# A delta-rule recurrence in steps of 64 tokens of two batches instead of 128 tokens of one

## The edit

A step is now 64 tokens of two batches: partitions 0 to 63 hold one batch, 64 to 127 another. There are still 24 steps. Even steps treat one pair of batches and odd steps the other, so a step's state comes from two steps before. The matrices are 64x64 with five levels. Each product becomes two, one on each half of the partitions. High and low parts, which were stacked along 128 contraction rows, become separate products. `level_z` and its followers work on 256 columns of all heads where it was 512. The identity product that began `level_tt` is replaced by ones kept in `zt`. Some evictions change engine: `stack_q` is on VectorE, `y_out` on ScalarE, `scaled_v` on GpSimd. The query has one scale per token instead of one per head. Levels of step g+2, the preparation of g+3 and g+4 and the solution of g and g+1 share one slot, and the steps are unrolled instead of looped. The attention result is stored by step and loaded in two halves for each batch.

```diff
+    C = P // 2
-    LEVELS = 6
+    LEVELS = 5
...
-                    mm(bank[:, j * P:(j + 1) * P], stk[i][:, 0, h, :], rhs, start=(j == 0), stop=False)
-                    x = mm(bank[:, j * P:(j + 1) * P], stk[i][:, 1, h, :], rhs, start=False, stop=(j == 3))
...
+            halves = [slice(half * C, half * C + C) for half in range(2)]
+            PARTS = ((0, 0), (0, 1), (1, 0))
+            def gram(n, bank, right):
+                dst, left = by_head(bank), stk_k[n % W]
+                for h in range(H):
+                    for a, b in PARTS:
+                        for r in halves:
+                            x = mm(dst[r, h, :], left[r, a, h, :], right[r, b, h, :],
+                                   start=(h == 0 and a + b == 0), stop=(h == H - 1 and a == 1))
...
             def level_z
...
                 for h in range(H):
-                    x = mm(dst[:, h], ahi[i][:, 0, h, :], src[:, h], start=(h == 0), stop=(h == H - 1))
+                    for r in halves:
+                        x = mm(dst[r, h], ahi_k[n % W][r, h, :], src[r, h], start=(h == 0), stop=(h == H - 1))
...
             def level_tt
...
-                mm(dst, ident16[:, :], src, start=True, stop=False)
                 for h in range(H):
-                    x = mm(dst[:, h], zt[lv][:, h, :], src[:, h], start=False, stop=(h == H - 1))
+                    for r in halves:
+                        x = mm(dst[r, h], zt[lv][r, h, :], src[r, h], start=(h == 0), stop=(h == H - 1))
...
+            def with_state(n, bank, left, stop):
+                hi, lo = s_hi[(n - 2) % 4], s_lo[(n - 2) % 4]
                 for h in range(H):
-                    mm(head(bank, h), stk[i][:, a, h, :], head(s_hi, h), start=(h == 0), stop=False)
-                    x = mm(head(bank, h), stk[i][:, a, h, :], head(s_lo, h), start=False,
-                           stop=(a == 0 and h == H - 1))
+                    for a, s in ((0, hi), (0, lo), (1, hi)):
+                        for r in halves:
+                            x = mm(head(bank, h)[r], left[r, a, h, :], head(s, h)[r],
+                                   start=(h == 0 and a == 0 and s is hi), stop=(stop and h == H - 1 and a == 1))
...
         @block.tensor
+            def emit(g):
+                do(transposes_q, g + 3)
+                do(from_state, g + 1)
+                do(level_z, g + 2, 1, (4, g + 1))
+                do(gram_k, g + 3)
+                do(level_tt, g + 1, 4, (0, g + 2))
+                do(level_t, g + 2, 1, (0, g + 2))
+                do(gram_q, g + 3)
+                do(level_z, g + 2, 2, (1, g + 2))
+                do(level_tt, g + 2, 1, (4, g + 1))
+                do(new_state, g)
+                do(level_tt, g + 2, 2, (1, g + 2))
+                do(level_t, g + 2, 2, (1, g + 2))
+                do(first_solution, g + 1)
+                do(query_state, g)
+                do(level_z, g + 2, 3, (2, g + 2))
+                do(residual, g + 1)
+                do(pair_transposes, g + 3)
+                do(level_t, g + 2, 3, (2, g + 2))
+                do(outputs, g)
+                do(level_tt, g + 2, 3, (2, g + 2))
+                do(level_z, g + 3, 0, (3, g + 2))
+                do(level_z, g + 2, 4, (0, g + 3))
+                do(correction, g + 1)
+                do(transposes_k, g + 4)
+                do(level_t, g + 3, 0, (3, g + 2))
+                do(level_tt, g + 3, 0, (3, g + 2))
...
+            for g in range(FIRST, LAST):
+                emit(g)
...
         @block.vector
+            def emit(g):
+                do(t_evict, g + 2, 0)
+                do(largest_q, g + 4)
+                do(stack_q, g + 3)
+                do(sums, g + 4)
+                do(z_evict, g + 2, 1)
+                do(masked_k, g + 3)
+                do(right_side, g + 1)
+                do(norm, g + 4)
+                do(z_evict, g + 2, 2)
+                do(masked_q, g + 3)
+                do(state_sum, g)
+                do(t_evict, g + 2, 2)
+                do(pairs, g + 3)
+                do(z_evict, g + 2, 3)
+                do(q_low, g + 4)
+                do(residual_of, g + 1)
+                do(state_lo, g)
+                do(z_evict, g + 3, 0)
+                do(z_evict, g + 2, 4)
+                do(solution, g + 1)
```

More of the change, by code:

```diff
@@ L84, in sba, with ring @@
             return stage_a.enter_context(nc.sbuf_tensor(name, shape, dt))
+        def ring(name, size, shape, dt):
+            return [sba(f"{name}{i}", shape, dt) for i in range(size)]
         def end_a(region):
@@ L108, in inverse_buffers @@
[L108 to L115, removed]
+        upper = const[:, P:P + C]
+        pair = const[:, P + C:P + 2 * C]
+        eye = const[:, P + 2 * C:P + 3 * C]
+        z_mask = [const[:, P + 3 * C + C // 2 * i:P + 3 * C + C // 2 * (i + 1)] for i in range(LEVELS)]
@@ L116, in delta_mix_mlp @@
+        wk = ring("wk", W, [P, H, C], F32)
+        wq = ring("wq", W, [P, H, C], F32)
+        ahi_k = ring("ahi_k", W, [P, H, C], F16)
+        alo_k = ring("alo_k", W, [P, H, C], F16)
+        tri = ring("tri", W, [P, H, C], F16)
+        trit = ring("trit", W, [P, H, C], F16)
+        zt = ring("zt", LEVELS, [P, H, C], F16)
+        beta_mask = ring("beta_mask", 2, [P, H, C], F32)
+        vraw = ring("vraw", VR, [P, HD], F32)
         vs_t = sba("vs_t", [P, HD], F32)
@@ L245, in delta_mix_mlp @@
         stage_b2.close()
-        kq_in = [sem(f"kq_in{i}") for i in range(RING)]
-        v_ld = [sem(f"v_ld{i}") for i in range(RING)]
-        b_ld = [sem(f"b_ld{i}") for i in range(NCH)]
+        kq_in = [sem(f"kq_in{i}") for i in range(KQ)]
+        v_ld = [sem(f"v_ld{i}") for i in range(VR)]
+        b_ld = sem("b_ld")
         const_ld = sem("const_ld")
@@ L260, in delta_mix_mlp @@
         pads = sem("pads")
-        ZEROS = NCH + 2 + LEVELS
+        NPADS = NK + 2 + LEVELS + 1
         ksq_ok = sem("ksq_ok")
-        sums_ok = sem("sums_ok")
-        sqrt_ok = sem("sqrt_ok")
+        maxq_ok = sem("maxq_ok")
+        sumk_ok = sem("sumk_ok")
+        sqk_ok = sem("sqk_ok")
         norm_ok = sem("norm_ok")
+        rnorm_ok = sem("rnorm_ok")
         knq_ok = sem("knq_ok")
[L267 to L270, removed]
-        bmask_ok = sem("bmask_ok")
[L272 to L287, removed]
+        khi_ok = sem("khi_ok")
+        klo_ok = sem("klo_ok")
+        qhi_ok = sem("qhi_ok")
+        qlo_ok = sem("qlo_ok")
+        trk_mm = sem("trk_mm")
+        trq_mm = sem("trq_mm")
+        stkk_ok = sem("stkk_ok")
+        stkq_ok = sem("stkq_ok")
+        bmask_ok = sem("bmask_ok")
+        gk_mm = sem("gk_mm")
+        gq_mm = sem("gq_mm")
+        wk_ok = sem("wk_ok")
+        wq_ok = sem("wq_ok")
+        ahk_ok = sem("ahk_ok")
+        alk_ok = sem("alk_ok")
+        ahq_ok = sem("ahq_ok")
+        alq_ok = sem("alq_ok")
+        pair_ok = sem("pair_ok")
+        tp_mm = sem("tp_mm")
+        tri_ok = sem("tri_ok")
+        T_BY_SCALAR = (1, 3)
+        z_mm = [sem(f"z_mm{i}") for i in range(LEVELS)]
+        z_sb = [sem(f"z_sb{i}") for i in range(LEVELS)]
+        t_mm = [sem(f"t_mm{i}") for i in range(LEVELS - 1)]
+        t_sb = [sem(f"t_sb{i}") for i in range(LEVELS - 1)]
+        tt_mm = [sem(f"tt_mm{i}") for i in range(LEVELS)]
+        tt_sb = [sem(f"tt_sb{i}") for i in range(LEVELS)]
         vs_ok = sem("vs_ok")
+        fy_ok = sem("fy_ok")
+        ks_mm = sem("ks_mm")
         r_ok = sem("r_ok")
@@ L384, in compact, with by_head, do, due @@
             m = 2 << i
[L385 to L405, removed]
+            return bank[:, 0:H * C // 2].rearrange("p (h k j) -> p h k j", h=H, j=m)
+        def by_head(bank):
+            return bank[:, :].rearrange("p (h t) -> p h t", h=H)
+        def do(op, n, *args):
+            if 0 <= n < STEPS:
+                op(n, *args)
+        def due(eng, sem, count):
+            if count > 0:
+                eng.wait_ge(sem, count)
         def head(t, h):
             return t[:, h * D:(h + 1) * D]
-        bank_tr = [banks[0], banks[1]]
+        FIRST, LAST = -4, STEPS - 1
+        bank_k, bank_q = banks[0], banks[1]
         bank_z, bank_t, bank_tt = banks[2], banks[3], banks[4]
@@ L448, in _, with load_kq @@
         def _(sp):
[L449 to L461, removed]
+            def load_kq(n):
+                due(sp, knq_ok, n - KQ + 1)
+                due(sp, qhi_ok, n - KQ + 1)
+                due(sp, qlo_ok, n - KQ + 1)
+                sp.dma_start(kq[n % KQ][:, 0, :], k_in[n]).then_inc(kq_in[n % KQ], 16)
+                sp.dma_start(kq[n % KQ][:, 1, :], q_in[n]).then_inc(kq_in[n % KQ], 16)
@@ new lines, in load_v, with store_y, load_x @@
+            def load_v(n):
+                due(sp, vs_ok, n - VR + 1)
+                sp.dma_start(vraw[n % VR][:, :], v_in[n]).then_inc(v_ld[n % VR], 16)
+            def store_y(n):
+                sp.wait_ge(y_ok, n + 1)
+                b = 2 * (n % 2)
```

(251 more changed lines are left out.)

850 lines of the change are left out of this document (291 added, 559 removed).

## The program it belongs to

```python
k_n = k / (norm(k) + 1e-06)
for t in range(S):
    y[:, :, t] = einsum('bhd,bhde->bhe', q[:, :, t], state)
    v_old = einsum('bhde,bhd->bhe', state, kt)
    state = state + bt * einsum('bhd,bhe->bhde', kt, vt - v_old)
# then on y: x*cos(x @ w_theta), x*sin(x @ w_theta), token mixing, relu block,
# and a layer norm with a 384 -> 1536 -> 384 block
```

## Where the time went without the edit

| | before |
|---|---|
| median of 3 runs | 1058.67 us (1057.24 to 1059.06) |
| the profiled execution, its own time | 1057.72 us |
| span of the profile | 1055.9 us |
| PE busy | 895.9 us (85%) |
| DVE busy | 687.3 us (65%) |
| ACT busy | 516.8 us (49%) |
| POOL busy | 520.5 us (49%) |
| instructions | 27611 |

### Profiler output for the unedited kernel

One profiled execution on the slowest core, in us unless ns is written; L12 is line 12 of the kernel. 1 busy time (PEld: TensorE's weight loads), 2 busy tenths in 40 slices (PEclk: granted clock), 3 DMA queues, 4 the chain that ended last, 5 costly groups with the idle time before them and its releaser, 6 DMA issues.

```text
span 1055.9 us, 27611 instructions
## 1 busy us (share of the span) xinstructions
PE 895.9 (85%) x10771; PEld 831.3 (79%) x10771; DVE 687.3 (65%) x1057; ACT 516.8 (49%) x889; POOL 520.5 (49%) x440
## 2 busy tenths in 40 slices
PE   2687878777777878767989989898999999999998
PEld 1576767666666767657979979798999999999998
DVE  6799999899989999879692672925533333333331
ACT  3587878678777878755341331414422322322320
POOL 4778787778778787437461341614322222222210
PEclk9899999999999999999999999999999999999999
DMA  8011111121211123013102020024110110110000
GB/s 291 3 39 48 47 54 43 35 62 33 62 35 61 34 62 107 17 69 115 58 15 76 0 89 0 15 97 146 57 46 16 30 45 15 30 45 15 30 23 23
DMA packets 36908, 55.13 MB, mean 52 GB/s; under 512 B 6464, under 2 KB 33344, under 8 KB 36800
## 3 DMA queue, kind: packets, MB, share of 16 engines
q1 hardware_dynamic: 36800, 53.59, 15.7%
HBM read 39.42 MB, written 14.16 MB: 51 GB/s over the span
## 4 chain that ended last, share of the span: by engine, by line
PE 38%; issue 22%; DVE 18%; POOL 17%; ACT 3%; DMA 0%; POOLq 0%; DVEq 0%; SPq 0%; ACTq 0%
PE bank L829 11%; PE bank L831 11%; PE bank L830 11%; POOL alo L1769 5%; DVE r L1256 3%; POOL nat L1760 3%; POOL beta_mask L1744 3%; POOL ksq L1739 2%; POOL ub_t L1776 1%; DVE turns L1252 1%; POOL nat L1763 1%; DVE r L1254 1%; DVE turns L1250 1%; DVE z L1264 1%; DVE wfull L1051 1%
## 5 line engine op out<-in xcount | busy, mean ns | idle before, releaser
L1694 ACT ACTIVATE h_hi<-bank 128x384 fp32r<-128x384 f32 x96 | 47.3, 492 | 147.9 <-PE bank L831 147.9
L1769 POOL TENSOR_TENSOR alo<-wfull,ahi 128x512 f16<-128x512 f32 x96 | 111.4, 1164 | 8.3 <-ACT ahi L1433 7.6
L1067 DVE TENSOR_TENSOR zt<-bank,const 128x512 f16<-128x512 f32 x144 | 98.9, 687 | 23.3 <-PE bank L647 21.1
L1382 DVE SCALAR_TENSOR_TENSOR h_lo<-bank,h_hi 128x384 fp32r<-128x384 f32 x96 | 53.3, 557 | 93.2 <-ACT h_hi L1694 93.2
L1433 ACT ACTIVATE trit<-bank 128x512 f16<-128x512 f32 x144 | 85.6, 594 | 32.5 <-PE bank L676 29.1
L829 PE MATMUL bank<-wtok,z 128*128 128x384 f32 x288 | 97.9, 340 | 2.7 <-DVE z L1264 2.6
L829 PE MATMUL bank<-xn_hi,w_hi 128*128 128x384 f32 x288 | 96.4, 335 | 3.6 <-issue 2.5
L830 PE MATMUL bank<-wtok,z 128*128 128x384 f32 x288 | 97.0, 337 | 0.0
L831 PE MATMUL bank<-wtok,z 128*128 128x384 f32 x288 | 96.9, 337 | 0.0
L831 PE MATMUL bank<-h_hi,w_lo 128*128 128x384 f32 x288 | 96.3, 334 | 0.0
L829 PE MATMUL bank<-h_hi,w_hi 128*128 128x384 f32 x288 | 96.3, 334 | 0.0
(11 more groups left out here) (173 smaller groups left out, 2868.7 us busy)
## 6 DMA issues: line engine op xcount, KB each, us to landing
kq<-k_tokens SPq DMA_DIRECT2D x24, 192.0 KB, 2.5
kq<-q_tokens SPq DMA_DIRECT2D x24, 192.0 KB, 2.5
vall<-v_tokens SPq DMA_DIRECT2D x4, 1152.0 KB, 11.8
vraw<-v_tokens SPq DMA_DIRECT2D x24, 192.0 KB, 3.4
x_attention<-y_t SPq DMA_DIRECT2D x24, 192.0 KB, 1.9
xn<-x_attention SPq DMA_DIRECT2D x4, 1152.0 KB, 5.9
x_second<-ut SPq DMA_DIRECT2D x24, 192.0 KB, 1.9
x<-x_second SPq DMA_DIRECT2D x8, 576.0 KB, 4.2
```

The costliest lines, as they stand in the source:

```text
L1067: v.tensor_tensor(first_half(zt[lv], lv), compact(bank_z, lv), mask, ALU.mult).then_inc(z_sb, 1)
L1382: v.scalar_tensor_tensor(h_lo[:, f, :], banks[2 + f % 3][:, 0:TB], 0.0, h_hi[:, f, :].bitcast(F32), ALU.max, ALU.subtract).then_inc(hlo_ok, 1)
L1694: a_.activation(h_hi[:, f, :], banks[2 + f % 3][:, 0:TB], ACT.Relu).then_inc(hhi_ok, 1)
L1769: g_.tensor_tensor(alo[o % RING][part], wfull[u % 2][:, :, :], ahi[o % RING][part], ALU.subtract)\
```

## A guess before measuring

The prediction took TensorE, at 14.7 us a step in place of 18.2, to bound the changed recurrence: 24 x (18.2 - 14.7) = 84 us gained, less about 5 us for pipeline filling, giving 980 us, range 920 to 1050 us.

## Measured

The edit cost 6.5% of the run time.

The changed kernel took 1128.08 us (median of 4 runs, 1124.51 to 1128.56) against 1058.24 us before: a ratio of 1.065, 95% interval 1.063 to 1.068. It is 70 us slower. The profiled execution took 1127.8 us, with a span of 1126.0 us.

The account below looks back on a forecast made before the run.

Parts of the forecast that it names:

- VectorE sets the pace, and its work falls from 17.0 to 11.8 us a step: In the recurrence: VectorE is busy 46.65 of 50 us before; smaller operations cut its work per step to 11.8 us.
- the chain of five levels: Serial part of a recurrence step: five levels of product, eviction, product, eviction, at some 2 us each, 10 us.
- TensorE's 14.7 us: Recurrence step on TensorE: 662 matmuls, 16.7 us one after the other, half if halves overlap fully; 14.7 us taken.
- The halves do not overlap and 64-row weight loads cost more ... 1180 us: Strongest way to be slower: 35 ns a pair, TensorE alone 23 us a step, near 1180 us; slower by over 0.2%: 0.20.
- The batch-loop boundaries and the longer filling: Unrolling the recurrence removes boundaries where TensorE stands idle; one more filling step in the pipeline costs about 5 us.

## Afterwards

### Why the prediction was wrong

The prediction gave 980 us (920 to 1050 us), from a step of 14.7 us, and a chance of 0.20 to a slower kernel; the kernel took 1128.1 us, 70 us more than before, with a step of 21.3 us.

**The main cause** is the split of every product into two on halves of the array, which doubles TensorE's instructions: 1348 a step in place of 675. With each pair of half-array products put back into one product over the whole array (the batches then mixed, everything else of the change kept) a step had 766 instructions and took 13.4 us, and the kernel 961.1 us, 167 us less. With the halves kept, but three narrow products per head and half joined into one wider one (the values then mixed), a step had 963 instructions and took 16.3 us, and the kernel 1022.5 us. Both runs also had a higher clock (0.92 and 0.83 in place of 0.63 in 250 to 300 us), so they show what the split costs, not by which of the two ways below.

**How the instructions cost time.** TensorE's instructions come in packets of 16 KB, 256 instructions. At full clock it works one block off in 2.02 us and then stands 1.73 us, in the middle of loops that wait for nothing; all 52 stops of over 0.4 us between 100 and 480 us fall on the same place modulo 256. At half clock, where TensorE is most of the time, a block is 4.04 us of work. Either way a block takes about 4 us, and a step has 5.3.

The two meet: each of the 17 falls of the clock between 90 and 500 us came 0.3 to 2.1 us behind such a stop. But a stop is not enough for a fall, and the low clock needs no stops: with whole-array products added the stops stayed and the clock read 1.00 (250 to 300 us), and with small weight loads added it stayed at half through the recurrence with one stop in 123 blocks. What keeps the clock low in the changed kernel stays open.

An estimate from the blocks: always at full clock a step would take 5.3 x 3.76 = 20 us, always at half clock and with no stops 5.3 x 4.04 = 21 us, and only with both mended 5.3 x 2.02 = 11 us, about VectorE's own 10.6. The first rests on 12 blocks; the run with whole-array products added, which took 1198.4 us, shows the stops at full clock but not this sum, as its added products alone take 7.3 us a step. The second is backed in part by the run with small weight loads added, which took 1284.8 us. How the 70 us divide between the two was not settled: no kernel was tried in which one limit is lifted and nothing is added.

**VectorE sets the pace, and its work falls from 17.0 to 11.8 us a step: right for its work.** By the windows it fell from 17.0 to 24.95/50 x 21.3 = 10.6 us. The level eviction took 424 ns (410 estimated); the eviction moved over from ScalarE was cheaper than thought, 692 ns in place of 1.2 us, and the two trit operations together 0.84 in place of 1.3 us. But VectorE no longer set the pace. Nor did the chain of five levels, put at 10 us: with whole-array products the same chain fitted in steps of 13.4 us.

**TensorE's 14.7 us: the step that failed.** The prediction read 25 ns a matmul at full clock, counted 662 matmuls, and took "partial overlap and imperfect packing". The count was right, and the halves overlap better than that: 16 ns each at full clock, 10.6 us a step. What failed is that two costs stood at nothing without a reason: the supply of instructions and the fall of the clock. The stops at full clock are 1.73 us a block, 9 us for the 5.3 blocks of a step; at half clock 662 matmuls of 27 ns are 17.9 us before any wait, where a whole step was to take 14.7. The pace read from the kernel before would go on holding only if TensorE got twice the instructions in less time at an unchanged clock. Before, a step asked for 2.6 blocks in 18.2 us, 6.9 us a block, and neither cost showed.

**"The halves do not overlap and 64-row weight loads cost more ... 1180 us"** named the right engine and nearly the right time, 23 us a step, for another reason, so that its closeness is luck: the halves do overlap. At half clock a matmul starts every 27 ns, and at full clock the stops fill the time.

**The batch-loop boundaries and the longer filling.** TensorE's idle stretch of 3.85 us at a boundary is gone; the first solution came at 58.7 us, 57.7 before. Both terms were small beside the 3 us that every step lost.

### What to carry to other kernels

Splitting a product into two smaller ones side by side in the array gave TensorE nothing here, even at its best: at full clock a pair of halves started every 32 ns, whatever its width from 32 to 64 columns, where one product over the whole array started every 25 ns with 48 columns and every 29 ns with 64. What it saved was VectorE's work. And the doubled instructions had to be brought: 256 of them, 128 matmuls with their weight loads, took 3.8 us on average at full clock, though they were worked off in 2.0. Count TensorE's instructions for each us that the new schedule is to take, beside the time in the array. Gaps of "issue" before instructions that wait for nothing, a fixed number of instructions apart, are the sign of it in a timeline.

### What the runs showed of the hardware

- In the changed kernel a new block of 256 TensorE instructions started 2.2 us or more after its packet began (2.5 in the median of the blocks that ended in a stop), and blocks that ended in a stop took 3.1 to 5.9 us, 3.9 in the median.
- Two 64x64 products on opposite partition halves overlap: in the changed kernel matmuls of 32, 48 and 64 columns all started every 16 ns at full clock and every 27 ns at half clock. 128x128 ones of 48 columns started every 25 ns at full clock (before) and every 40 ns at half clock (whole-array run), so at either level the pair took longer than the one.
- The granted clock went between its two levels, 1.2 and 2.4 GHz, all through the changed recurrence (mean 0.63 in 250 to 300 us), where before it stood at 1.00 in that stretch; with wider products or whole-array ones its mean was 0.83 and 0.92 there. It rose at 103.0 us, behind work without a stop from 99.5 us on, and fell at 109.8 us, behind the stop that ended at 107.77 us. The Trainium skill, TensorE: Matmul & The Clock Gate, Part 1, says that the throttled state is the default and activity releases it; the trace agrees as far as these two changes go. The run with added weight loads stands beside it: there the clock stayed at half until 696 us, though TensorE was at work almost without a stop.
- The clock that a page shows before the first recorded change is not measured; the pace of the matmuls told it (in the run with added weight loads 53 ns for a pair of halves where the page showed 1.00, and the same in the changed kernel up to 85.9 us).
